# The fourth bits fill of a head behind the score tile that followed it

## The edit

TensorE issues the fourth bits fill at step 5, behind that step's score tile, in place of step 4. ScalarE drains it at the start of step 5, ahead of that step's exponential, in place of behind the third one in step 4. The very first bits fills (heads 0 and 1) stay as they were.

```diff
@@ ScalarE
                     for t in range(T):
                         c = p * T + t
+                        if t == 5 and not last:
+                            drain_work(h + 2, PREP - 1, p)
                         next_exp(2 * T * g + c, c, last)
...
                         if t in (3, 4) and not last:
-                            for i in range(4 * (t - 3), 4 * (t - 2)):
+                            for i in range(4) if t == 3 else range(4, PREP - 1):
                                 drain_work(h + 2, i, p)
@@ TensorE
-            def bits_of_head(h, p):
+            def bits_of_head(h, p, first, last):
 
-                for i in range(4, PREP):
+                for i in range(first, last):
                     fill_work(h, i, p, PREP * h + i - 2)
...
                         if begin and t == 0:
-                            bits_of_head(1, 1)
+                            bits_of_head(1, 1, 4, PREP)
...
                             if not last:
-                                bits_of_head(h + 2, p)
+                                bits_of_head(h + 2, p, 4, PREP - 1)
+                        if t == 5 and not last:
+                            bits_of_head(h + 2, p, PREP - 1, PREP)
```

## The computation

```python
q_bits = (np.einsum('bhsd,dk->bhsk', q, proj) > 0)      # 6 bits, the same for k
mask = q_bucket[:, :, :, None] == k_bucket[:, :, None, :]
scores = scale * np.matmul(q, k.transpose(0, 1, 3, 2))
scores = np.where(mask, scores, -1000000000.0)
attn = softmax(scores)
x = attn @ v                       # to 1536 x 512
x = experts(x)                     # 8 experts of 192 rows each, chosen by sorted logits
h = x @ w_in
out = (h * sigmoid(h)) @ w_out
```

## Baseline

| | |
|---|---|
| time, median of 3 | 754.45 us (754.21 to 754.48) |
| the profiled execution: its time | 754.26 us |
| the profiled execution: span | 752.5 us |
| TensorE busy, whole span | 731.3 us (97%) |
| VectorE busy | 467.8 us (62%) |
| ScalarE busy | 262.2 us (35%) |
| window 130 to 160 us: TensorE, VectorE, ScalarE, GpSimd | 30.00, 25.71, 23.01, 17.88 us of 30 |

### Its profile

One profiled execution on the slowest core, in us unless ns is written; L12 is line 12 of the kernel. 1 busy time (PEld: TensorE's weight loads), 2 busy tenths in 40 slices (PEclk: granted clock), 3 DMA queues, 4 the chain that ended last, 5 costly groups with the idle time before them and its releaser, 6 DMA issues.

```text
span 752.5 us, 19363 instructions
## 1 busy us (share of the span) xinstructions
PE 731.3 (97%) x7793; PEld 633.3 (84%) x7793; DVE 467.8 (62%) x1088; ACT 262.2 (35%) x546; POOL 155.7 (21%) x192
## 2 busy tenths in 40 slices
PE   8999999999998999999999999999999999999996
PEld 5788888888876599999999999888887888788885
DVE  4888888888889988879679523633334333243331
ACT  5787787877761121221222123210122101311011
POOL 5635565575450101101101110000002000100002
PEclk9999999999999999999999999999999999999999
DMA  6375465646430455446336477200001000000001
GB/s 147 62 172 144 116 153 133 147 110 166 110 93 3 145 198 178 142 143 221 129 127 227 152 266 261 76 1 0 1 1 56 0 0 0 28 28 0 0 0 56
DMA packets 59106, 75.07 MB, mean 100 GB/s; under 512 B 28752, under 2 KB 43088, under 8 KB 58160
## 3 DMA queue, kind: packets, MB, share of 16 engines
q1 hardware_dynamic: 56560, 67.15, 30.4%
q0 software_dynamic: 2208, 7.21, 2.9%
q10 hardware_dynamic: 288, 0.01, 0.0%
HBM read 64.92 MB, written 6.29 MB: 95 GB/s over the span
## 4 chain that ended last, share of the span: by engine, by line
PE 88%; DVE 5%; ACT 2%; issue 2%; POOL 1%; DMA 1%; DVEq 0%; POOLq 0%; ACTq 0%
PE quad_ps L1556 17%; PE quad_ps L1444 11%; PE quad_ps L1456 10%; PE quad_ps L1272 9%; PE score_ps L1539 8%; PE quad_ps L1539 8%; PE quad_ps L1241 3%; PE quad_ps L1213 3%; PE score_ps L1255 2%; PE side_ps L1255 2%; PE side_ps L1381 2%; PE score_ps L1256 2%; PE side_ps L1256 2%; DVE area L1035 1%; PE quad_ps L1219 1%
## 5 line engine op out<-in xcount | busy, mean ns | idle before, releaser
L1556 PE MATMUL quad_ps<-y_s,w_in_s 128*128 128x512 f32 x576 | 137.8, 390 | 2.7 <-DVE y_s L1162 2.0
L1556 PEld LDWEIGHTS quad_ps<-y_s,w_in_s 128*128 128x128 f32 x576 | 107.9, 188 | 26.1 <-DVE y_s L1162 2.8
L1180 DVE TENSOR_TENSOR gate<-quad_ps,sig 128x512 f32<-128x512 f32 x48 | 33.2, 692 | 146.4 <-ACT sig L658 146.4
L534 ACT ACTIVATE att_area<-att_area 128x768 f32<-128x768 f32 x96 | 90.2, 939 | 49.6 <-DVE att_area L871 49.2
L658 ACT ACTIVATE sig<-quad_ps 128x512 f32<-128x512 f32 x48 | 28.7, 598 | 210.5 <-PE quad_ps L1556 210.5
L1444 PE MATMUL quad_ps<-area,experts_w 128*128 128x192 f32 x512 | 96.1, 335 | 2.0 <-ACT area L618 1.6
L1456 PE MATMUL quad_ps<-area,experts_w 128*128 128x192 f32 x512 | 87.2, 328 | 0.0
L1444 PEld LDWEIGHTS quad_ps<-area,experts_w 128*128 128x128 f32 x512 | 81.8, 190 | 2.7 <-ACT area L618 2.7
L1456 PEld LDWEIGHTS quad_ps<-area,experts_w 128*128 128x128 f32 x512 | 82.9, 190 | 0.0
L1539 PE MATMUL score_ps<-w_out_s,gate_s 128*128 128x512 f32 x288 | 72.6, 389 | 0.0
L1539 PE MATMUL quad_ps<-w_out_s,gate_s 128*128 128x512 f32 x288 | 72.6, 389 | 0.0
(11 more groups left out here) (180 smaller groups left out, 1152.8 us busy)
## 6 DMA issues: line engine op xcount, KB each, us to landing
experts_w<-in_moe_w SPq DMA_DIRECT2D x15, 2048.0 KB, 8.7
att_area<-in_v SPq DMA_DIRECT2D x64, 192.0 KB, 3.7
experts_w<-in_moe_w_in SPq DMA_DIRECT2D x8, 512.0 KB, 5.7
w_out_raw<-in_moe_w_out SPq DMA_DIRECT2D x4, 1024.0 KB, 8.1
experts_w<-in_k SPq DMA_DIRECT2D x16, 192.0 KB, 3.3
experts_w<-in_q SPq DMA_DIRECT2D x16, 192.0 KB, 3.6
k_bits<-k_parts SPq DMA_DIRECT2D x16, 192.0 KB, 2.9
x_rows<-att_area SPq DMA_DIRECT2D x8, 384.0 KB, 3.0
```

What stands on the lines that cost most here:

```text
L534: nc.scalar.activation(probs[c % 3], probs[c % 3], ACT.Exp, scale=-1.0, bias=neg_max[:, c:c + 1], accum_out=row_sum[:, c:c + 1]).then_inc( ...
L1180: nc.vector.tensor_tensor(gate[:, :], layer_ps[f % 2][:, 0:GT], sig[:, :], ALU.mult).then_inc(s_mul, 1)
L1556: done = nc.tensor.matmul(layer_ps[f % 2][:, 0:GT], w_in_s[:, a, w_cols], y_s[:, c, b, :], start=(c == 0 and a + b == 0), stop=(c == DC - ...
```

## Measured

New time over old: 0.9950, so faster.

| | median | runs |
|---|---|---|
| kernel before, beside the first timing | 754.21 us (752.07 to 754.48) | 5 |
| changed kernel, first timing | 749.84 us (748.70 to 750.93) | 5 |
| kernel before, on the chip of the first four experiments | 753.12 us (751.85 to 754.91) | 22 |
| changed kernel, repeated there | 749.51 us (748.55 to 750.47) | 6 |

The ratio is 0.9950 (95% interval 0.9935 to 0.9966) in the first timing and 0.9950 (0.9936 to 0.9965) in the second. The change makes the kernel faster by about 3.6 us (753.12 - 749.51), 0.5%; the forecast was a gain of 1.8 us, a time of 752.7 us and a range that ended at 751.1 us.

What follows compares the result with a forecast made beforehand. TensorE was taken to set the pace, until a loop through ScalarE's copy of the weighted sums closes first after the change. 13 x 0.12 + 0.25 = 1.8 us gained gave 752.7 us, between 751.1 and 754.4.

Steps and rivals of the forecast that it cites:

- The outcome given the best chance: Whole kernel: faster by over 0.2%, chance 0.56, against 0.35 for within 0.2% and 0.09 for slower.
- the loop that was to close: Last drain, exponential, transposition, copy, row transposes: closes first after the change, leaving about 0.12 of 0.25 us a head.
- The delay of the row transposes: Step 5 onward: exponential 0.29 us later, copy of the weighted sums about 0.1 us later, ending near 130.71.
- the 0.2 us that the forecast thought TensorE had to spare: Before the row transposes, which started at 130.96: perhaps 0.2 us of room behind the copy, counting the hand-over.
- TensorE's one wait for another engine: Fourth bits fill, waiting for the bank ScalarE drains from the first: 3.8 us in 13 heads, priced about 0.25 each.
- 13 x 0.12 + 0.25: Sum over attention's heads: 0.12 us kept in each of 13, plus 0.25, a gain of 1.8 us or 0.24%.

Runs made afterwards that it cites:

- the first four experiments: Changed kernel repeated, 749.51 us; it with head 0's fourth fill put back, 751.37; it with a spare TensorE product, 749.97; kernel before with that product, 753.52.

## Looking back

### Why the prediction was wrong

**The main cause of the gain.** TensorE worked through all but about 0.4 us of a steady head, and 0.24 us of these it waited for the bank that its fourth bits fill needs; with the score tile moved in front, the wait is gone. The kernel went from 753.12 to 749.51 us. The third and fourth bits fills and their wait took 0.94 us of each steady head and now take 0.70. Net, a steady head went from 13.34 to 13.15 us, which is 2.2 to 2.5 us over the heads behind the first, and head 0 gave 1.02 us more. With head 0's fill alone put back, the stretch from the first score tile to the first weighted product went back from 18.29 to 19.31 us, and the later heads kept their 13.15 us.

**Right: the direction, where the wait was and its size.** The outcome given the best chance, faster by over 0.2%, came. The forecast took 0.25 us a head for the wait; the product starts show 0.24 in the steady heads.

**Half right: the loop that was to close.** The forecast said that a loop from the last drain through the exponential, transpositions and exponentials, ScalarE's copy of the weighted sums and TensorE's row transposes (the fills of head h+2 with transposed rows) would close before TensorE's own work does. It does close: TensorE now idles 0.19 us in front of the row transposes. With 0.17 us of spare copy on ScalarE behind the drain, the changed kernel lost 0.14 us a head and the old order nothing (753.18 against 753.19 us). With 0.17 us of spare product on TensorE the changed kernel's steady stretch stayed at 183.09 us.

**Wrong: that this loop takes half of the gain back.** The forecast kept 0.12 us of 0.25 in each steady head and gave the rest to the loop. Measured, 0.24 us came at the bits fills, 0.03 were lost at the weighted product, and the row transposes' later start cost next to nothing: 0.19 us stayed. The sum had two errors in it that partly cancel.

The delay of the row transposes was taken too short. A drain that runs alone takes 0.58 us and not half of a pair's 1.03. From the end of the copy (127.56) to the transposes' weight load (127.79) the hand-over takes 0.23 us, so the 0.2 us that the forecast thought TensorE had to spare was 130.96 - 130.61 - 0.23 = 0.12 in the head it read. The wait in front of the row transposes and their slower start came to 0.16 + 0.05 = 0.21 us, where the forecast had 0.13. Taken by itself, that error would have eaten the gain: 0.24 - 0.21 - 0.03 (at the weighted product) = 0.00.

What the delay costs was taken too high. In the kernel before there was a second wait of 0.2 us a head, for ScalarE's first row drain (of the bank that the first of these fills went to), in front of the x rows (the product in step 4 that turns head h-1's weighted sums into rows of x): 0.32 us from weight load to weight load where 0.12 is normal. It comes behind the row transposes, and it ends at a time that does not depend on them: 2.92 us after the last product of step 2's score tile, before and after the change. So the later row transposes only used up that wait. The forecast read the list of waits, called the fourth fill TensorE's one wait for another engine, and so did not know it. A spare product in the old order, in front of step 3's score tile, shows the wait without the change: the kernel took 753.52 us against 753.12, within the interval, although it is 14 x 0.17 = 2.4 us of work, and the x rows' gap shrank from 0.32 to 0.14 us.

Over the heads behind the first, the forecast's terms give 12 x 0.12 + 0.25 = 1.7 us; the traces show 2.2 to 2.5, so 0.5 to 0.8 us of the miss lie here.

**Wrong: head 0 counted as one of the others.** "13 x 0.12 + 0.25" gives head 0 a share of 0.12 us; it was worth 1.02, and these 0.9 us are the larger part of the miss. With only head 0's fourth fill put back, the stretch up to the first weighted product grew by 1.02 us. The timeline of the kernel before shows why:

```profile
25.52 0.28 PE L1256 MATMUL side_ps<-k_bits,q_bits 128*128 128x256 f32 x1
...
25.63 0.41 PE L1215 MATMUL quad_ps<-k_parts,proj_high 128*128 128x384 f32 x1
...
26.17 0.96 ACT L534 ACTIVATE att_area<-att_area 128x768 f32<-128x768 f32 x1
...
27.25 1.04 ACT L528 ACTIVATE k_bits<-quad_ps,below 64x384 fp32r<-64x384 f32 x2
...
27.87 0.19 PEld L1219 LDWEIGHTS quad_ps<-q_parts,proj_high 128*128 128x128 f32 x1 [1.21 <-ACT k_bits L528]
```

Head 0 has no x rows to make, so its first bits fill starts 0.11 us after the last score product; in a steady head the x rows stand between, 1.36 us. The fills are therefore early, and their first drain stands behind step 4's exponential until 27.25. The waits were read from 40 us on, and this one lies before.

Together the two make 1.4 to 1.7 us of the 1.8 between the forecast gain and the measured 3.6; the rest is in the spread of the runs.

**The absolute time.** 749.84 us in the first timing lies 4.6 us under the 754.45 from which the forecast counted. About 1 us of that is the level of the runs: the kernel before itself had medians of 753.12 and 753.19 us in later timings.

**Half of the change moves nothing.** The last drain stands behind the third drain and in front of step 5's exponential in both programs: ScalarE's instructions have the same order. Only TensorE's order changed, and the later start of the drain and exponential comes from its fill being later. (A drain behind that exponential was not tried.)

On busy shares the Trainium skill, page "Perfetto Trace Analysis", section "Identifying the Most-Contended Engine", says that the busy share of matmuls is no good measure of how near TensorE is to its limit, because pipelined instructions look smaller in the trace. The trace agrees that it is no good measure, though here the share looked too large: TensorE was busy 30.00 of 30 us in the window from 130 us in the kernel before, with 0.24 + 0.20 us of waiting in each head of 13.34 us. The same page, "Summary: the profiler window per engine type", puts the passing on of a semaphore outside the recorded span of an instruction. The trace fits this: 0.23 us lie between the copy's end and the load it frees, in no instruction's span; what they are made of no run here shows.

### What to carry to other kernels

Before pricing the removal of a wait, measure every piece of the bounding engine's period from start to start and compare like pieces (0.32 against 0.12 us in front of the x rows): a short wait can hide inside the modelled end of the instruction before it, and an existing wait later in the loop can absorb the delay that a reordering causes. Price the first and last rounds of a loop by their own rows, since the engine that is late in the steady rounds may be much later there. To find out which path is tight, put the same small spare instruction on each engine in turn; it is free wherever there is room. Where it costs, the path has no room left, but a second path can end at the same time, as the copy's and the row drain's do here, and then shortening one of them alone should gain nothing.

### What was not expected of the hardware

- A drain of 64 x 384 behind another one adds 0.46 us (1.04 us for two), and takes 0.58 us alone.
- TensorE's row transposes loaded weights 0.23 us after the end of ScalarE's copy that they waited for, and the profile gave the releaser as "issue"; the same kind of wait in front of the x rows (0.20 us) had no entry at all in the list.
- A product of 384 columns in front of a score tile costs TensorE 0.17 us by the starts of its neighbours, and 14 of them (2.4 us of work) change the time of the whole kernel by 0.4 to 0.5 us, within the spread of the runs, in either order.
- With the program unchanged, the granted clock fell to 1.2 GHz for two stretches of about 3.4 us behind attention in one trace and not in the next; the part behind attention took 537.3 and 534.7 us.
